# Reciprocals of the softmax sums: 8 columns on VectorE and a spread on GpSimd, in a fused attention and two-layer network kernel

### Which function is being tuned?

```python
def _attn_ref(q, k, v, n_sink, window):
    scores = (1.0 / np.sqrt(D)) * np.matmul(q, k.transpose(0, 1, 3, 2))
    keep = is_sink | in_window            # key < n_sink, or 0 <= query - key < window
    scores = np.where(keep, scores, -1e9)
    a = np.exp(scores - np.max(scores, axis=-1, keepdims=True))
    a = a / (np.sum(a, axis=-1, keepdims=True) + 1e-09)
    return np.matmul(a, v)

def _moe_ref(x, w_in, w_out):             # 512 -> 2048 -> 512
    h = x @ w_in
    g = np.where(h >= 1, h, np.where(h <= -1, 0.0, (h + 1) ** 2 / 4))
    return g @ w_out

def _moe2_ref(x, w_gate, w_val, w_out):   # 512 -> 1536 -> 512
    return (1 / (1 + np.exp(-(x @ w_gate))) * (x @ w_val)) @ w_out
```

### Which lines change?

The reciprocal is taken in place of 8 columns. GpSimd copies the 8 columns, each repeated 64 times, to `x_tokens`. Pairs use the two buffers of `x_tokens` in turn, for the spread and for what comes after it, where before one buffer held the spread and the other one the rest; the waits change with it. Some places in `BESIDE` are others: the high parts of keys 3 steps earlier, the low parts of queries 1 step later, the weighting 0.6 later, the reciprocal 0.2 earlier, the turn of the reciprocals 0.6 earlier, their copy 0.2 later. Fillers stand beside three units of tile 0 and not six.

```diff
-FILLERS, LATER_FILLERS, FILLED_UNITS, FILL_BANK = 8, 3, 6, 5
+FILLERS, LATER_FILLERS, FILLED_UNITS, FILL_BANK = 8, 3, 3, 5
...
-BESIDE = dict(sum=2, scores=0, neg=-0.1, exp=1, high_q=-2.3, high_k=1.5, low_q=-2.65, low_k=0.55, load=6.2, gather=2, turn_sinks=5.8, copy_sinks=5.3,
-              weigh_sinks=9.5, turn=5.2, copy=4.3, weigh=6.6, norm=10.2, turn_x=10.1, high_x=9.8, low_x=10.7, values=10.6, sinks=9.9, cut_sinks=-3.2,
-              low_sinks=5.7, overlay=0.3, inverse=6, turn_inverse=7.9, copy_inverse=7.4)
+BESIDE = dict(sum=2, scores=0, neg=-0.1, exp=1, high_q=-2.3, high_k=-1.5, low_q=-1.65, low_k=0.55, load=6.2, gather=2, turn_sinks=5.8,
+              copy_sinks=5.3, weigh_sinks=9.5, turn=5.2, copy=4.3, weigh=7.2, norm=10.2, turn_x=10.1, high_x=9.8, low_x=10.7, values=10.6, sinks=9.9,
+              cut_sinks=-3.2, low_sinks=5.7, overlay=0.3, inverse=5.8, turn_inverse=7.3, spread=5.4, copy_inverse=7.6)
...
                     place(at, "inverse", pair)
+                    place(at, "spread", pair)
                     place(at, "turn_inverse", action=lambda pair=pair: self.turn_inverse(pair))
...
-                    own.wait_ge("s_inverse", 2 * pair + 2)
+                    own.wait_ge("s_spread", pair - KC + 1)
                     opened(step)
                     for n in range(TB):
-                        done = ten.transpose(bk[:, n * P:(n + 1) * P], xtok[:, 0, n, :], identity[:])
+                        done = ten.transpose(bk[:, n * P:(n + 1) * P], xtok[:, pair % 2, n, :], identity[:])
...
                     own.wait_ge("s_inverse", 2 * pair + 1)
-                    own.wait_ge("s_turned_x", pair)
-                    vec.reciprocal(xtok[:, 0, :, :].rearrange("p n (h d) -> p (n h) d", h=geo.per), rinv[:, i, :, :].rearrange(
-                        "p n h -> p (n h)").unsqueeze(2).to_broadcast([P, TB * geo.per, HD])).then_inc(sem["s_inverse"], 1)
+                    vec.reciprocal(rinv[:, i, :, :], rinv[:, i, :, :]).then_inc(sem["s_inverse"], 1)
...
-                    x = xtok[:, 1, :, :].rearrange("p n c -> p (n c)")
+                    x = xtok[:, pair % 2, :, :].rearrange("p n c -> p (n c)")
...
-                    own.wait_ge("s_x_low0", pair)
-                    sca.copy(xtok[:, 1, :, :].rearrange("p n c -> p (n c)"),
+                    sca.copy(xtok[:, pair % 2, :, :].rearrange("p n c -> p (n c)"),
                              bank[order.bank[("turn_inverse", pair)]][:, :]).then_inc(sem["s_inverseT"], 1)
...
+                elif kind == "spread":
+                    pair, = at
+                    i = pair % 2
+                    own.wait_ge("s_inverse", 2 * pair + 2)
+                    own.wait_ge("s_x_low0", pair - 1)
+                    gps.tensor_copy(xtok[:, i, :, :].rearrange("p n (h d) -> p (n h) d", h=geo.per), rinv[:, i, :, :].rearrange(
+                        "p n h -> p (n h)").unsqueeze(2).to_broadcast([P, TB * geo.per, HD])).then_inc(sem["s_spread"], 1)
```

More of the change, by code:

```diff
@@ L605, in build @@
                      "s_low_k", "s_qk", "s_neg", "s_exp", "s_gather", "s_turned", "s_pv", "s_inverse", "s_norm",
-                     "s_probT", "s_probT_laid", "s_overlay", "s_shares", "s_inverseT", "s_sinks_turned", "s_sinksT", "s_sinks_high", "s_vsink_high", "s_vsink_low", "s_sinks_pv", "s_turned_x", "d_w0", "d_w1",
+                     "s_probT", "s_probT_laid", "s_overlay", "s_shares", "s_inverseT", "s_spread", "s_sinks_turned", "s_sinksT", "s_sinks_high", "s_vsink_high", "s_vsink_low", "s_sinks_pv", "s_turned_x", "d_w0", "d_w1",
                      "d_w2", "s_weight_high_scalar", "s_weight_high_vector", "s_weight_low", "s_up", "s_down", "s_half", "s_limited", "s_full",
@@ L921, in _ @@
                     own.wait_ge("s_x_high0", t * KC + kc + 1)
-                    vec.tensor_tensor(x_low(t, kc), xtok[:, 1, :, :].rearrange("p n c -> p (n c)"), x_high(t, kc).bitcast(F32),
+                    vec.tensor_tensor(x_low(t, kc), xtok[:, (t * KC + kc) % 2, :, :].rearrange("p n c -> p (n c)"), x_high(t, kc).bitcast(F32),
                                       ALU.subtract).then_inc(sem["s_x_low0"], 1)
@@ L1098, in _ @@
                     own.wait_ge("s_norm", t * KC + kc + 1)
-                    sca.copy(x_high(t, kc), xtok[:, 1, :, :].rearrange("p n c -> p (n c)")).then_inc(sem["s_x_high0"], 1)
+                    sca.copy(x_high(t, kc), xtok[:, (t * KC + kc) % 2, :, :].rearrange("p n c -> p (n c)")).then_inc(sem["s_x_high0"], 1)
                 elif kind == "high_x":
```

### What does the profiler show before the change?

The page is one execution under the profiler, slowest core; times in us unless marked ns, Lnnn a source line. Parts: engine busy times, 40 slices in busy tenths (PEclk is TensorE's granted clock), DMA queues, the critical chain, the costliest instruction groups (busy, mean ns, idle before and its releaser), DMA issues.

```text
span 697.8 us, 9259 instructions
## 1 busy us (share of the span) xinstructions
PE 668.3 (96%) x3171; PEld 527.8 (76%) x3171; DVE 284.0 (41%) x558; ACT 308.4 (44%) x739; POOL 290.2 (42%) x282
## 2 busy tenths in 40 slices
PE   7999999997889899999999999999999999999998
PEld 5886776775667667688887888888888888888886
DVE  5746557555666765645434231111121111211111
ACT  6976567665546566455555451112321122321122
POOL 5877367555535676256677640002220002300021
PEclk9999999999999999999999999999999999999999
DMA  4754234332321332234455430002130002310011
GB/s 136 208 154 123 84 87 135 106 107 73 101 66 46 107 108 64 57 88 115 123 159 150 122 106 0 1 0 61 46 120 1 0 1 62 122 44 0 1 30 61
DMA packets 68767, 55.44 MB, mean 79 GB/s; under 512 B 5040, under 2 KB 57648, under 8 KB 68720
## 3 DMA queue, kind: packets, MB, share of 16 engines
q1 hardware_dynamic: 68032, 54.45, 27.5%
q10 hardware_dynamic: 688, 0.39, 0.2%
HBM read 55.35 MB, written 3.15 MB: 84 GB/s over the span
## 4 chain that ended last, share of the span: by engine, by line
PE 80%; DVE 5%; issue 5%; ACT 4%; DMA 3%; POOL 3%; SPq 0%; DVEq 0%; ACTq 0%; POOLq 0%
PE bank L678 23%; PE bank L679 23%; PE bank L680 23%; DVE x_tokens L910 2%; PE bank L701 2%; PE bank L716 2%; PE bank L736 1%; PE bank L702 1%; POOL weight_low_early L1232 1%; PE bank L667 1%; POOL weight_low_late L1232 1%; DMA weight_stage<-in_w_in 1%; PE bank L775 1%; DVE neg_scores L879 1%; DMA weight_stage<-in_w_val 1%
## 5 line engine op out<-in xcount | busy, mean ns | idle before, releaser
L1232 POOL TENSOR_TENSOR weight_low_early<-weight_stage,weight_high_early 128x512 fp32r<-128x512 f32 x122 | 161.1, 1327 | 294.3 <-ACT weight_high_early L1117 291.4
L964 DVE TENSOR_TENSOR g_full<-bank,half_activated 128x512 f32<-128x512 f32 x84 | 57.9, 689 | 236.2 <-PE bank L680 192.5
L678 PE MATMUL bank<-x_high,weight_high_early 128*128 128x512 f32 x324 | 130.7, 403 | 1.5 <-POOL weight_low_early L1232 1.5
L680 PE MATMUL bank<-x_high,weight_low_early 128*128 128x512 f32 x324 | 126.7, 391 | 0.0
L679 PE MATMUL bank<-x_low,weight_high_early 128*128 128x512 f32 x324 | 126.6, 391 | 0.0
L1135 ACT CAST g_high<-g_full 128x512 fp32r<-128x512 f32 x84 | 52.0, 619 | 102.6 <-DVE g_full L964 102.4
L1117 ACT CAST weight_high_early<-weight_stage 128x512 fp32r<-128x512 f32 x117 | 70.8, 617 | 45.5 <-PE bank L680 20.5
L969 DVE TENSOR_TENSOR g_low<-g_full,g_high 128x512 fp32r<-128x512 f32 x84 | 69.1, 822 | 52.1 <-ACT g_high L1135 51.9
L678 PE MATMUL bank<-g_high,weight_high_early 128*128 128x512 f32 x192 | 79.8, 416 | 0.0
L679 PE MATMUL bank<-g_low,weight_high_early 128*128 128x512 f32 x192 | 76.4, 398 | 0.0
L680 PE MATMUL bank<-g_high,weight_low_early 128*128 128x512 f32 x192 | 76.4, 398 | 0.0
(11 more groups left out here) (112 smaller groups left out, 1062.4 us busy)
## 6 DMA issues: line engine op xcount, KB each, us to landing
weight_stage<-in_w_mid SPq DMA_DIRECT2D x42, 256.0 KB, 2.7
weight_stage<-in_w_in SPq DMA_DIRECT2D x40, 256.0 KB, 2.8
weight_stage<-in_w_out SPq DMA_DIRECT2D x22, 256.0 KB, 2.7
k_raw<-in_kT SPq DMA_DIRECT2D x48, 99.0 KB, 2.6
weight_stage<-in_w_gate SPq DMA_DIRECT2D x18, 256.0 KB, 2.9
weight_stage<-in_w_val SPq DMA_DIRECT2D x18, 256.0 KB, 3.0
out<-out_stage SPq DMA_DIRECT2D x12, 256.0 KB, 2.1
q_raw<-in_qT SPq DMA_DIRECT2D x32, 64.0 KB, 2.4
```

What stands on the lines that cost most here:

```text
L678: ten.matmul(dst, lhs[0], rhs[0], start=first, stop=False)
L680: return ten.matmul(dst, lhs[1], rhs[0], start=False, stop=last)
L964: vec.tensor_tensor(gfull[:, i, :], bk[:, :], half[:, i, :], ALU.max if net == 0 else ALU.mult).then_inc(sem["s_full"], 1)
L1232: gps.tensor_tensor(slot_low[slot], wstage[:, n % STAGES, :], slot_high[slot].bitcast(F32), ALU.subtract).then_inc(sem["s_weight_low"], 1)
```

### How fast was the old version?

| | us |
|---|---|
| time, median of 3 runs | 700.03 |
| lowest, highest | 699.16, 700.38 |
| profiled execution: time | 699.54 |
| profiled execution: span | 697.8 |
| TensorE busy (matmuls) | 668.3 (96%) |
| VectorE busy | 284.0 (41%) |
| ScalarE busy | 308.4 (44%) |
| GpSimd busy | 290.2 (42%) |
| mean granted clock of TensorE | 0.993 |

### What happened to the run time?

New time over old: 0.9886, so faster.

| | before | after |
|---|---|---|
| time, median of 4 runs each | 700.2 us | 692.03 us |
| lowest, highest | 699.16, 701.31 | 691.35, 693.46 |
| ratio, 95% interval | | 0.9886 [0.9864, 0.9908] |
| profiled span | 697.8 us | 690.4 us |
| TensorE busy, rest of the span | 668.3, 29.5 us | 664.9, 25.5 us |

A forecast was written before the change was run, and what follows sets the result against it. TensorE was taken to bound the kernel almost throughout, held up by in-order neighbours from 76 to 300 us. Sum: 700.0 - 8 (holds) - 1 (maxima, probabilities) - 1.5 (clock) = 689.5 us, range 684 to 696 with 8 chances in 10.

The forecast's parts named there:

- eight reciprocals of 3.35 us on VectorE: At the four transposes of each pair, TensorE waits for 512-column reciprocals, 10.8 us in all; the change removes them from VectorE.
- bounded it by 1.29 us: GpSimd's spread, new on the path: its copy takes at most 1.29 us, like a two-operand pass over 128x512.
- one other pass of GpSimd ahead of the spread: In GpSimd's queue: up to one more such pass delays the spread; transposes start 1.6 to 2.9 us after row sums.
- the 3 or so that the prediction left: At the transposes of eight pairs: 0.3 to 0.4 us of each 1.35 us hold was expected to stay.
- the term of 8 us: At the transposes of the spread reciprocals: shorter TensorE holds over the eight pairs gain about 8 us.
- 1 us for maxima and probabilities: VectorE, freed of 3 us per pair, hands these on sooner; touches 2.6 us of TensorE waits, worth 1 us.
- 1.5 us for one of the stretches of low clock: Two stretches holding a reciprocal ran at clock 0.86, costing about 1.7 us apiece; one should go, gaining 1.5 us.
- The strongest way to a slower kernel: Spread waits in GpSimd's queue, delaying low parts of keys and weights, so scores wait: about 703 us; slower given 0.07.
- The fillers were called worthless: Fillers beside three fewer units: worth nothing either way.
- the predicted 10.5 us: Whole kernel: the gain from 700.0 to 689.5 us, made of 8, 1 and 1.5 us.

### Why was the prediction right, and which of its terms were not?

**The cause of the gain.** The prediction put the gain down to eight reciprocals of 3.35 us on VectorE, for whose results TensorE stood still before the turn (its four transposes of the reciprocals, once for each pair of heads). That holds. A reciprocal of 512 columns took 3.35 us, one of 8 columns 0.20 us, and TensorE's waits at the turn fell from 10.8 to 5.8 us. The kernel went from 700.2 to 692.03 us, a ratio of 0.9886 [0.9864, 0.9908]. With three of the new places in the old kernel (high parts of keys, low parts of queries, weighting) and its long reciprocals kept, the ratio was 0.9993 [0.9978, 1.0007], and the waits at the turn 9.2 us. With the short reciprocals, GpSimd's spread and all old places it was 0.9847 [0.9796, 0.9898], and the waits at the turn 0.9 us. So the short reciprocal is the cause; the new places add nothing to it.

The Trainium skill, VectorE: DVE Perf Modes, section "First, the fixed hardware budget", says that the reciprocal is an iterative divide with a repeat count of 8. If every element is divided so, whether or not its input repeats, a reciprocal costs several times a copy of the same columns; this step is an inference from the page. The traces agree in kind: the copy of the same 512 columns on VectorE took 0.43 us, the reciprocal 3.35 us.

**The price of the spread.** The spread is the copy that repeats the 8 reciprocals over 512 columns. The prediction had no row for a copy on GpSimd and bounded it by 1.29 us, a pass with two operands over 128x512. It took 0.61 us as a rule and 1.10 us at most, so this was on the safe side. The error lay in the queue: the prediction allowed one other pass of GpSimd ahead of the spread. At the second pair four stood there (1.29, 0.73, 0.90 and 1.01 us); the reciprocals were ready at 105.92 us, and the spread began at 109.82. TensorE was held for 2.17 us, where the longest hold before was 1.9. So 5.8 us of holds stayed and not the 3 or so that the prediction left (0.3 to 0.4 us at each of eight turns; in fact three turns had none and five had 0.6 to 2.2 us), and the term of 8 us was in truth 5.0. That the queue is at fault was shown by putting the spread on VectorE, right behind the reciprocal: all holds at the turn went, and the kernel took 683.65 us, a ratio of 0.977 [0.9744, 0.9797] to the kernel before. With the new places the move to GpSimd thus gave away about 8 us (692.03 - 683.65), as much as the change gained; 5.8 us of them are the holds, and some of the rest goes with a higher granted clock (0.995 against 0.993 in the profiled executions). It isn't the engine alone: with all old places the spread stood on GpSimd too, and the holds were 0.9 us and the time 687.89 us. What cost was the spread's place in GpSimd's order against the place of the turn in TensorE's.

**The neighbours on VectorE.** The prediction gave 1 us for maxima and probabilities that come sooner from a VectorE with less to do. The wait of the turned probabilities for the maxima did fall by 0.9 us in the same stretch, 60 to 300 us, from 3.1 us to 2.2 (L716 before and L717 after are this turn):

```profile
PE bank L716 <- DVE neg_max L879: 3.1, 5, 1.4
```

But the size came right by luck. With the short reciprocals and all old places this wait was 3.1 us as before, and with the long reciprocals and three of the new places it was 2.5 us. So the new places lowered it, and a freer VectorE by itself didn't; the wait of the scores for the probabilities stayed too (3.3 us before, 3.5 after, 3.2 with the old places). And a wait came that the prediction didn't see: 2.3 us, seven times, where the matmuls of the scores wait for the subtraction on VectorE that gives the low part of the probabilities of the sink keys. The weighting had gone 0.6 steps later, and in TensorE's order the scores then stood ahead of it. These are the instructions of TensorE before the change and after it, at the same place of the order (the scores are L701 before and L702 after, the weighting L667 and L668):

```profile
94.36 1.09 PE L667 MATMUL bank<-probT,values 128*64 128x128 f32 x12
95.38 0.39 PE L701 MATMUL bank<-k_high,q_cut 128*128 128x260 f32 x1
```

```profile
94.48 0.39 PE L702 MATMUL bank<-k_high,q_cut 128*128 128x260 f32 x1 [0.24 <-DVE prob_sinkT_cut L903]
...
94.93 1.09 PE L668 MATMUL bank<-probT,values 128*64 128x128 f32 x12
```

Before, 1.09 us of weighting filled the time in which VectorE emptied the bank that the turned sinks and the next scores share. This wait is in every kernel that was run with the late weighting (2.0 to 2.4 us), with long reciprocals or short ones, and in neither of the two with the early one. The cuts of keys and queries are not its cause, as 2.0 us of it stayed with them back at their old places.

**The clock.** The prediction took 1.5 us for one of the stretches of low clock that should go, and counted two before. There were three (at 157, 197 and 284 us: mean granted clock 0.86, 0.88 and 0.86 in 12, 14 and 12 us, thus by length times missing clock about 1.7 us lost in each, 5 us in all) and two after (at 108 and 164 us: 0.86 and 0.72 in 12 us each, thus 1.7 and 3.4 us, again 5 us). A stretch went, but another one was twice as long; the mean of the whole run stayed at 0.993. In the profiled executions this term is nothing. This is the row of the one that the prediction left out (bounds, length, TensorE busy and instructions, granted clock, DMA share, GB/s):

```profile
197.00:211.00 14.00, 12.16 (x62) 0.88 0.27 75
```

The first of the two after follows the hold of 2.17 us: the granted clock was 1.00 up to 111 us, and 0.50, the lower of the two levels (1.2 of 2.4 GHz), from 112 to 115 us. Over more executions the record leaves room for a part of the term: twenty further runs of the kernel before had a median granted clock of 0.990, the four of the kernel after 0.992. That is up to 1.4 us by the same estimate (0.002 of 697 us), and no run settles it.

**The other side, and the fillers.** The strongest way to a slower kernel was named as GpSimd's queue holding back its other work while the spread waits for the reciprocal. It came the other way round: the spread waited for the queue, and GpSimd waited for reciprocals 1.6 us in all. The 703 us given for that case had no sum behind them. The fillers were called worthless; with fillers beside six units of the first tile again, and not three, the ratio was 0.9895 [0.9874, 0.9916] against 0.9886 [0.9864, 0.9908], no difference beyond the interval.

**The sum.** TensorE's idle time fell by 5.0 us at the turn, 1.0 at the turn of the probabilities, 1.0 at the weighting and 0.2 at the products of the networks, and grew by 2.7 us at the scores (2.3 of them the new wait) and 0.6 at the weighting of tile 0. That makes the 4.0 us by which it fell in all (29.5 to 25.5), but for rounding. The busy time fell by 3.4 us, of which 2.6 are fillers taken out of the first 60 us (9.0 to 6.4 us busy). They gave the span little, since fillers also stand in gaps: with six units filled the busy time was 667.3 us and the idle time 24.5. Up to the first turn the kernel after is 0.6 us ahead, and 0.3 us with six units filled. So the predicted 10.5 us were 8.2, made of a smaller main term, little or no gain of clock, a wait that wasn't seen, and shorter waits for which the prediction had no cause or the wrong one. The mechanism was right; that the total came as near as 2.3 us is in part luck.

**What stays open.** With short reciprocals and GpSimd's spread, the old places gave 687.89 us against 692.03, 4 us less; the intervals overlap, but at a mean clock of 0.992 or 0.993 two runs with the old places took 687.7 and 688.08 us, and three of the kernel after 691.35 to 692.16. Two parts of them were undone singly: the turn 0.6 steps later (692.29 us) and the cuts of keys and queries at their old places (692.0 us). Each shortened the waits at the turn, to 2.8 and 4.8 us, and neither the time. The weighting at its old place alone wasn't tried; the 2.3 us of the wait above are its likeliest share. Nor was the spread on VectorE tried with the old places, nor on GpSimd at another place of its order.

### What carries over to other kernels?

Here a reciprocal was paid by the columns that it wrote: take it on the few distinct values and repeat them with a copy (3.35 us against 0.20 and 0.43). When a step on the critical path moves to a less busy engine, read what stands ahead of it in that engine's order at that point, not the engine's busy share: GpSimd was idle for over a third of 60 to 300 us (147 us busy of 240), and at one pair the spread still began 3.9 us after its input was there. After a table of places has been changed, look for waits at the instructions that changed order, and try the new mechanism with the old table.

### What was new of the hardware?

The executions of one kernel differed with the mean granted clock. With the short reciprocals and all old places the four runs took 685.75, 687.7, 688.08 and 692.86 us at a mean clock of 0.998, 0.992, 0.993 and 0.985. A lead of a few us in one execution can thus be a stretch of low clock, and not the kernel.

VectorE and GpSimd hold each other up. With the spread on VectorE its copy took 0.43 us at five of eight pairs, but 0.63, 1.17 and 1.28 us at three where GpSimd had begun an instruction 0.3 to 0.4 us earlier. This is the longest:

```profile
104.94 1.30 POOL L1237 TENSOR_TENSOR weight_low_early<-weight_stage,weight_high_early 128x512 fp32r<-128x512 f32 x1 [2.25 <-ACT weight_high_early L1122]
...
105.25 1.28 DVE L916 COPY x_tokens<-row_inverse 128x512 f32<-128x512 f32 x1
```

In the kernel after, the spread on GpSimd took 1.10 us instead of 0.61 where VectorE had begun a subtraction of two operands in SBUF just ahead of it:

```profile
282.68 0.69 DVE L968 TENSOR_TENSOR g_low<-g_full,g_high 128x512 fp32r<-128x512 f32 x1
282.74 1.10 POOL L1202 COPY x_tokens<-row_inverse 128x512 f32<-128x512 f32 x1 [0.56 <-DVE row_inverse L910]
```

The Trainium skill, SBUF — State Buffer, section "Who interferes with whom", says that the two engines share a pair of ports under an exclusive lock. By that section a VectorE copy in a two-port mode contends with GpSimd for it, and whoever issues first has the pair for the whole instruction; a VectorE instruction with two inputs in SBUF contends with a GpSimd one that reads SBUF. Both rows agree with such a lock, though no row shows which mode the copy was in: GpSimd's pass ended at 106.24 us, and the copy 0.29 us behind it, at 106.53; VectorE's ended at 283.37, and the spread 0.47 us behind it, at 283.84. The price was 0.85 us in the one and 0.49 us in the other.
